# An eleventh buffer for expert units, and the slot pick of the first group ahead of the last unit

### What is the reference?

```python
logits = x @ phi                                # (1536, 32)
d = softmax over the tokens of logits
slot_input = (d.T @ x).reshape(8, 4, 512)
for e in range(8):
    h = np.maximum(slot_input[e] @ w1[e], 0.0)  # w1[e]: 512 x 1024
    slot_out[e] = h @ w2[e]                     # w2[e]: 1024 x 512
c = softmax over the slots of logits
return c @ slot_out.reshape(32, 512)
```

### What does the change do?

The ring gets an eleventh buffer, `wex`, over the first part of `x2`; the eleventh unit's load waits for `si_ready` in place of `ew_used`. What lay there moves: `hrel` and `hT` are split by group, the first group's stay, the second group's and `cT` lie over the buffer `wec1`, and `so` over `wec2`. The combination weights' transposes come after the sixth, seventh and eighth unit in place of the second, third and sixth, with ScalarE's copies in the same order, and swap banks 5 and 6. The first group's slots are picked ahead of the last unit (`LAST`), in place of after it.

```diff
-    NRING = NEARLY + NCK + NWEB + 1
+    NRING = NEARLY + NCK + NWEB + 2
...
-        hrel = sb("hrel", [P, NG, F2])
-        hT = sb("hT", [P, NG, KF2, P])
-        cT = sb("cT", [3 * SLOTS, NTILE, P], F32R)
+        wex = sb("wex", [P, KD * F2])
+        hrel0 = sb("hrel0", [P, F2])
+        hT0 = sb("hT0", [P, KF2, P])
...
-        wec = sb("wec", [P, NCK, KD * F2])
+        wec = [sb("wec0", [P, KD * F2])]
+        mid = ExitStack()
+        wec.append(sb("wec1", [P, KD * F2], F32, mid))
+        mid.close()
+        hrel1 = sb("hrel1", [P, F2])
+        hT1 = sb("hT1", [P, KF2, P])
+        cT = sb("cT", [3 * SLOTS, NTILE, P], F32R)
...
+        wec.append(sb("wec2", [P, KD * F2]))
...
-        so = hrel[:, 0, :].rearrange("p (g n) -> p g n", n=DM)
+        so = wec[2][:, 0:NG * DM].rearrange("p (g n) -> p g n", n=DM)
...
             sp.wait_ge(lg_ready, 1)
+            load_ew(sp, NRING - 2)
+            sp.wait_ge(si_ready, 1)
             load_ew(sp, NRING - 1)
             for L in range(NRING, len(EW)):
                 sp.wait_ge(ew_used, L - NRING + 1)
...
-            layer1(0)
-            layer1(1)
-            combination_transposed(0)
-            layer1(2)
-            combination_transposed(1)
-            layer1(3)
-            layer1(4)
+            def pick_slots(g):
+
+                pe.wait_ge(so_set, g + 1)
+                return pe.matmul(bank[7][0:96, :], pick[:, g, :, :], so[:, g, :], start=(g == 0), stop=(g == NG - 1))
+
+            for L in range(5):
+                layer1(L)
             turn(0)
             layer1(5)
+            combination_transposed(0)
+            layer1(6)
+            combination_transposed(1)
+            layer1(7)
             combination_transposed(2)
-            layer1(6)
-            layer1(7)
-            pe.wait_ge(cT_set, TH)
             layer2(8)
             turn(1)
-            for L in range(9, LAST + 1):
+            for L in range(9, LAST):
                 layer2(L)
-            for g in range(NG):
-                pe.wait_ge(so_set, g + 1)
-                last = pe.matmul(bank[7][0:96, :], pick[:, g, :, :], so[:, g, :], start=(g == 0), stop=(g == NG - 1))
+            pick_slots(0)
+            layer2(LAST)
+            last = pick_slots(1)
             last.then_inc(sf_ready, 1)
```

More of the change, by code:

```diff
@@ L101, in clustered_attention_rational_ffn_soft_moe @@
         xs.close()
-        hrel = sb("hrel", [P, NG, F2])
-        hT = sb("hT", [P, NG, KF2, P])
-        cT = sb("cT", [3 * SLOTS, NTILE, P], F32R)
-        beside = sb("beside", [P, KD * B * S - NG * F2 - NG * KF2 * P - NTILE * P])
+        wex = sb("wex", [P, KD * F2])
+        hrel0 = sb("hrel0", [P, F2])
+        hT0 = sb("hT0", [P, KF2, P])
+        assert KD * F2 + F2 + KF2 * P == KD * B * S
         phi_sb = sb("phi_sb", [P, KD, SLOTS])
@@ L148, in clustered_attention_rational_ffn_soft_moe @@
         web = sb("web", [P, NWEB, KD * F2])
-        wec = sb("wec", [P, NCK, KD * F2])
+        wec = [sb("wec0", [P, KD * F2])]
[5 more added lines that the diff above has]
+        cT = sb("cT", [3 * SLOTS, NTILE, P], F32R)
+        beside = sb("beside", [P, KD * F2 - F2 - KF2 * P - NTILE * P])
+        wec.append(sb("wec2", [P, KD * F2]))
+        assert NCK == 3
+        hrel, hT = (hrel0, hrel1), (hT0, hT1)
         assert KD * F2 == 2 * KD * TOK
@@ L271, in ew_buf @@
             if b_ < NEARLY + NCK:
-                return wec[:, b_ - NEARLY, :]
+                return wec[b_ - NEARLY][:, :]
             if b_ < NEARLY + NCK + NWEB:
                 return web[:, b_ - NEARLY - NCK, :]
-            return wet[:, :]
+            return wet[:, :] if b_ == NEARLY + NCK + NWEB else wex[:, :]
         def load_ew(sp, L, part=range(4)):
@@ L391, in combination_transposed @@
                 for c in range(NCH):
-                    last = pe.transpose(bank[5 + i_ % 2][0:96, c * P:(c + 1) * P], c3[:, i_, c, :].bitcast(F32), ident[:, :])
+                    last = pe.transpose(bank[6 - i_ % 2][0:96, c * P:(c + 1) * P], c3[:, i_, c, :].bitcast(F32), ident[:, :])
                 last.then_inc(cT_ready, 1)
@@ L412, in turn @@
                         last = pe.transpose(bank[3 + half][:, f * P:(f + 1) * P],
-                                            hrel[:, g, (4 * half + f) * P:(4 * half + f + 1) * P], ident[:, :])
+                                            hrel[g][:, (4 * half + f) * P:(4 * half + f + 1) * P], ident[:, :])
                     last.then_inc(hT_ready, 1)
@@ L419, in layer2 @@
                     pe.wait_ge(hT_set, 2 * (g + 1))
+                    pe.wait_ge(cT_set, 2 + g)
                 if L < LAST:
@@ L426, in layer2 @@
                         pe.wait_ge(last_in[j], 16)
-                    last = pe.matmul(bank[5 + g][32 * j:32 * j + 32, :], hT[:, g, 2 * c4 + f, 32 * j:32 * j + 32],
+                    last = pe.matmul(bank[5 + g][32 * j:32 * j + 32, :], hT[g][:, 2 * c4 + f, 32 * j:32 * j + 32],
                                      w[:, j, f, :], start=(c4 == 0 and f == 0), stop=(c4 == 3 and f == 1))
                 last.then_inc(ew_used, 1)
-            layer1(0)
-            layer1(1)
-            combination_transposed(0)
-            layer1(2)
-            combination_transposed(1)
-            layer1(3)
-            layer1(4)
+            def pick_slots(g):
[3 more added lines that the diff above has]
+                layer1(L)
             turn(0)
             layer1(5)
+            combination_transposed(0)
+            layer1(6)
+            combination_transposed(1)
+            layer1(7)
             combination_transposed(2)
-            layer1(6)
-            layer1(7)
-            pe.wait_ge(cT_set, TH)
             layer2(8)
             turn(1)
-            for L in range(9, LAST + 1):
+            for L in range(9, LAST):
                 layer2(L)
-            for g in range(NG):
-                pe.wait_ge(so_set, g + 1)
-                last = pe.matmul(bank[7][0:96, :], pick[:, g, :, :], so[:, g, :], start=(g == 0), stop=(g == NG - 1))
+            pick_slots(0)
+            layer2(LAST)
+            last = pick_slots(1)
             last.then_inc(sf_ready, 1)
@@ L476, in relu @@
                 for n1 in range(N1):
-                    act.activation(hrel[:, g, n1 * DM:(n1 + 1) * DM], H1[g][n1][:, :], ACT.Relu).then_inc(h1_set, 1)
+                    act.activation(hrel[g][:, n1 * DM:(n1 + 1) * DM], H1[g][n1][:, :], ACT.Relu).then_inc(h1_set, 1)
             def combination_out(i_):
@@ L481, in combination_out @@
                 act.copy(cT[:, i_ * NCH:(i_ + 1) * NCH, :],
-                         bank[5 + i_ % 2][0:96, :].rearrange("p (c n) -> p c n", n=P)).then_inc(cT_set, 1)
+                         bank[6 - i_ % 2][0:96, :].rearrange("p (c n) -> p c n", n=P)).then_inc(cT_set, 1)
+            relu(0)
             combination_out(0)
             combination_out(1)
-            relu(0)
+            relu(1)
             combination_out(2)
-            relu(1)
             for g in range(NG):
@@ L550, in vector_moe @@
                     dve.wait_ge(hT_ready, 2 * g + half + 1)
-                    dve.tensor_copy(hT[:, g, 4 * half:4 * half + 4, :].rearrange("p f n -> p (f n)"), bank[3 + half][:, :]).then_inc(hT_set, 1)
+                    dve.tensor_copy(hT[g][:, 4 * half:4 * half + 4, :].rearrange("p f n -> p (f n)"), bank[3 + half][:, :]).then_inc(hT_set, 1)
             dve.wait_ge(sf_ready, 1)
```

### Where does the old version spend its time?

How to read it: one execution, slowest core, us unless ns; L and a number is a source line. 1 busy time by engine, 2 the same in 40 slices (tenths; PEclk the granted TensorE clock), 3 DMA queues, 4 the chain that set the end, 5 groups by cost and what they waited for, 6 DMA issues and landing times.

```text
span 661.6 us, 8382 instructions
## 1 busy us (share of the span) xinstructions
PE 587.8 (89%) x2885; PEld 387.3 (59%) x2885; DVE 462.9 (70%) x778; ACT 354.7 (54%) x644; POOL 161.0 (24%) x106
## 2 busy tenths in 40 slices
PE   2385999999999999879899999999999999987974
PEld 1143555454555554534588788788888888863321
DVE  4274757575656566756799999999999999964103
ACT  4032656656656565556666666666666666631202
POOL 0021585857576757630000000000000000000000
PEclk9995999999999999999999999999999999998988
DMA  8997959494959292527067777775555855494995
GB/s 181 216 254 193 282 148 272 127 278 123 280 119 289 63 303 49 191 109 273 1 250 291 259 289 295 275 291 195 196 200 195 292 216 192 142 366 158 384 348 190
DMA packets 75882, 145.15 MB, mean 219 GB/s; under 512 B 31968, under 2 KB 42304, under 8 KB 69696
## 3 DMA queue, kind: packets, MB, share of 16 engines
q1 hardware_dynamic: 75840, 144.62, 68.5%
HBM read 101.81 MB, written 19.92 MB: 184 GB/s over the span
## 4 chain that ended last, share of the span: by engine, by line
PE 63%; DVE 20%; ACT 5%; DMA 4%; issue 4%; SPq 3%; DVEq 0%; ACTq 0%
PE bank L733 12%; PE bank L720 12%; PE bank L1014 11%; PE bank L1000 9%; PE bank L977 7%; DVE pmax L1242 2%; PE bank L401 2%; DVE hd L676 2%; DVE hd L679 2%; DVE gh L673 2%; DVE gl L682 2%; PE bank L933 2%; DVE hw L656 2%; SPq L777 2%; DMA wec<-in_moe_w_dram 2%
## 5 line engine op out<-in xcount | busy, mean ns | idle before, releaser
L1242 DVE TENSOR_REDUCE pmax<-bank 128x1 f32<-128x384 f32 x192 | 103.0, 555 | 73.6 <-PE bank L977 72.8
L1094 ACT ACTIVATE pr<-bank 128x384 f32<-128x384 f32 x192 | 90.1, 491 | 107.6 <-PE bank L1000 105.3
L720 PE MATMUL bank<-xhl,wr 128*128 128x512 f32 x576 | 138.5, 390 | 1.1 <-DMA wr<-w_kept_dram 1.0
L720 PEld LDWEIGHTS bank<-xhl,wr 128*128 128x128 f32 x576 | 107.8, 188 | 25.0 <-DMA wr<-w_kept_dram 2.0
L733 PE MATMUL bank<-wr,gh 128*128 128x512 f32 x384 | 118.3, 389 | 0.0
L885 POOL TENSOR_TENSOR psm<-pr,psm 128x768 f32<-128x768 f32 x52 | 94.8, 1824 | 45.2 <-ACT pr L1094 45.2
L1000 PE MATMUL bank<-ops 128*128 128x384 f32 x384 | 97.3, 351 | 0.2 <-DMA ops<-mrow 0.2
L977 PE MATMUL bank<-ops 128*128 128x384 f32 x192 | 77.5, 411 | 17.4 <-DVE pmax L1242 7.3
L1014 PE MATMUL bank<-pr,vn 128*64 128x384 f32 x384 | 83.0, 510 | 10.1 <-ACT ou L1100 10.1
L733 PEld LDWEIGHTS bank<-wr,gh 128*128 128x128 f32 x384 | 72.1, 188 | 14.9
L1000 PEld LDWEIGHTS bank<-ops 128*128 128x128 f32 x384 | 67.6, 190 | 20.4 <-issue 12.0
(11 more groups left out here) (157 smaller groups left out, 654.0 us busy)
## 6 DMA issues: line engine op xcount, KB each, us to landing
wr<-w_kept_dram SPq DMA_DIRECT2D x48, 1024.0 KB, 4.8
w_kept_dram<-wsplit SPq DMA_DIRECT2D x32, 512.0 KB, 4.4
wea<-in_moe_w_dram SPq DMA_DIRECT2D x32, 512.0 KB, 6.5
wec<-in_moe_w_dram SPq DMA_DIRECT2D x20, 512.0 KB, 6.4
ops<-hi SPq DMA_DIRECT2D x48, 192.0 KB, 5.3
wraw<-in_moe_w_in_dram SPq DMA_DIRECT2D x16, 256.0 KB, 5.3
wraw<-in_moe_w_out_dram SPq DMA_DIRECT2D x16, 256.0 KB, 5.3
web<-in_moe_w_dram SPq DMA_DIRECT2D x8, 512.0 KB, 7.2
```

What stands on the lines that cost most here:

```text
L720: last = pe.matmul(hbank[n % HB][:, :], wr[:, n % WR, 0, w_, kd * P:(kd + 1) * P], xhl[:, c, x_, kd, :], start=(i_ == 0), stop=(i_ == len( ...
L1094: act.activation(pr[:, n % PR, head, :], sbank[e % SR][:, 0:HALF], ACT.Exp, scale=SCALE).then_inc(exp_done, 1)
L1242: dve.tensor_reduce(pmax[:, idx // 2, idx % 2:idx % 2 + 1], mbank[n % 2][:, 0:HALF], AX.X, ALU.max).then_inc(mx_taken, 1)
```

### How fast was the old version?

| | |
|---|---|
| time, median of 3 | 666.57 us (665.25 to 667.4) |
| time of the profiled execution | 663.39 us |
| its span in the trace | 661.6 us |
| mean granted TensorE clock | 0.982 |
| PE busy | 587.8 us, 89% |
| DVE busy | 462.9 us, 70% |
| ACT busy | 354.7 us, 54% |
| POOL busy | 161.0 us, 24% |
| read from HBM | 101.81 MB |

### Faster or slower?

Faster: a run takes 0.71% less time than it did.

| | before | after |
|---|---|---|
| time, median | 667.4 us (11 runs, 663.0 to 671.01) | 662.23 us (11 runs, 660.54 to 667.09) |
| ratio, 95% interval | | 0.9929 (0.99 to 0.9959) |
| time of the profiled execution | 663.39 us | 663.35 us |
| its span | 661.6 us | 661.5 us |
| first expert matmul starts | 607.19 us | 610.23 us |

The change makes the kernel 0.4 to 1.0% faster: 4.7 us by the ratio, 2.7 to 6.7 us by its interval. The two profiled executions hide that: their spans are equal, because the stages ahead of the experts, whose computation is the same in both, took 3.0 us longer in the execution after. Eight traces of this study (the two here and six further on) start the first expert matmul anywhere from 607.19 to 614.41 us.

The account below looks back on a forecast made before the run. The prediction took waiting for expert weights as the bound, with TensorE the nearer limit after the change. 3.5 + 2.2 - 1.0 gave 4.7 us, cut to 4.3 for late pieces: 662.3 us, range 660.6 to 664.8.

Parts of the forecast that it names:

- The stream starts 4.2 us earlier: Expert weight loads: one of the last six starts at 604.80 us, no gap follows, and everything behind lands 4.2 us earlier.
- TensorE becomes the nearer limit and saves 3.5 us: Before the last two units: TensorE is idle only 3.45 us before 639.79 us, so about 3.5 us is saved there.
- The clock gives back 2.2 us: Last two units: without the wait, mostly at 2.4 GHz, some 5.1 us in place of 7.28 us, 2.2 us less.
- The pick costs 1 us and gives nothing: First group's pick ahead of the last unit: costs about 1 us, gives nothing back, since it ran during ScalarE's copy.
- The second and third terms: In the sum: 2.2 us saved by the last two units' higher clock, and 1.0 us lost to the moved pick.
- The slow case that was named: Last four units: TensorE, without slack, gets the low clock, adding 4 x 1.85 us, about 669.5 us; slower had chance 0.05.

### Why the time was forecast right, and three of its four reasons were not

**The main cause.** The last six of sixteen expert units, 2.1 MB each, stream in at about 387 GB/s and end last. Before, the DMA engines stood still while TensorE made the slot inputs (at most 16 GB/s from 603 to 610 us), since the eleventh unit waited for the first expert unit's buffer. The eleventh buffer lets the stream start 4.35 us earlier against the first expert matmul (1.98 us after it before, 2.37 us ahead of it now). With only this undone, all other edits kept, the kernel took 667.2 us, against 666.7 us before and 662.2 us (661.9 us when run again) with the change; the ratio to before is 1.001 (0.9985 to 1.0036). The gain of 4.7 us (2.7 to 6.7) is that shift, as far as it reaches the last landing: with the load at its old time TensorE got the last piece 38.0 us after the first expert matmul, and 35.0 and 34.2 us after it in two traces with the change. The stretch from that matmul to the last slot result, 43.2 us before, was 40.1 and 39.3 us in them.

**The stream starts 4.2 us earlier.** It held: 4.35 us between the issues, each against the first expert matmul. That everything behind it lands as much earlier held only in part: the last piece came 3.0 and 3.8 us earlier. The Trainium skill, DMA: Bandwidth & Descriptors, in the section Anatomy of one DMA — SWDGE (gpsimd) path, says that DMA engines do not wait on semaphores and that the wait is on the sequencer that issues. The traces agree: in the kernel before, the engines moved 0 GB/s at 607 to 609 us while SyncE waited for TensorE, with a buffer's worth of memory that nobody read.

**TensorE becomes the nearer limit and saves 3.5 us.** The limit failed, whatever the size. The prediction compared the shift with TensorE's one visible wait (3.45 us) and took the smaller. The last two units did start 2.4 and 3.7 us earlier in the two traces with the change (about 30.2 and 28.9 us after the first expert matmul, 32.6 us before). But in every traced version with the full loads TensorE waited for pieces within the last unit too; these waits are 0.2 to 0.3 us in the rows and easy to miss. From the last piece that TensorE waited for to the unit's end it was 1.90 to 1.92 us: in the changed kernel, with the first pick behind the last unit, with the last unit in the order of the others, with the eleventh load at its old time, and in the kernel before with four matmuls added in its wait. With half of the last load left out and as many matmuls, the last unit took 1.94 us in place of 4.31 us, and the stretch from the first expert matmul to the last slot result was 2.4 us shorter. So the landing is the limit after the change as well, and what counts is how much earlier the last piece lands.

**The clock gives back 2.2 us.** This failed too. The low clock was real (0.50 at 642 to 644 us, the level of 1.2 GHz, after TensorE had waited 3.45 us), but it cost next to nothing. With four added matmuls in the old wait the granted clock stayed at 1.00, and the last two units took 7.21 us in place of 7.28 us. In the kernel before, the last bytes moved before 644.6 us, the last piece was there at 645.0 to 645.2 us (an estimate from the other traces), and the last unit ended 1.9 to 2.1 us later, so the low clock can have cost 0.2 us at most. Nor is the 5.1 us forecast for the two units at 2.4 GHz what TensorE needs: with their data there they took 3.9 us (1.92 and 1.94 us, with half of the last load left out). The rest of the 7.21 us was waiting for pieces.

**The pick costs 1 us and gives nothing.** The price is right, 1.03 us in the chain, though the 1.96 us it was read from are four records of two matmuls and not four matmuls. But no cost of it shows at the end: with it behind the last unit, TensorE came to that unit about 1 us earlier and waited for the same piece. It gives 0.1 us: from the last unit's end to the last slot result it is 3.22 us with the pick ahead and 3.35 us without, in the traces of the changed kernel and of the one with the pick behind. Whole times don't set the two apart (662.2 and 660.6 us, intervals 0.99 to 0.9959 and 0.9887 to 0.9946).

**The sum.** 3.5 + 2.2 - 1.0, cut to 4.3, came near the 4.7 us partly by luck. The second and third terms have no counterpart of their own in the runs: the last two units with the pick between them were forecast at 6.1 us and took about 6.7 and 7.2 us in the two traces with the change, against 7.28 us before, as they ended with the last landing. One term was the right sum, the shift of the stream less what the stream loses on its way: 4.35 us at the first issue, 3.1 and 3.9 us in the stretch. The slow case that was named, the low level over the last four units (4 x 1.85 us more, which makes 669.7 us and not 669.5), is in neither trace of the changed kernel: the granted clock is 1.00 from 614 to 649 us in both. The step that went wrong is the one that looked at TensorE's idle time ahead of the last two units to find the slack, and not at when the last piece lands against the end.

What stays open: the two traces of the changed kernel have stretches of 40.1 and 39.3 us; in the first, the first expert unit ran at the low clock, so that the next load was issued 6.0 us after the eleventh unit's and not 4.36 us, and from the eleventh unit's issue to the last piece the stream took 37.3 us and not 36.5 us. With the pick behind it was 5.7 us and 36.9 us. That the later second load delays the stream fits these, but wasn't tried alone. Nor do the traces show why the whole times differ by 4.7 us and the stretches by 3.1 and 3.9 us; the interval holds both.

### What carries over to other kernels?

Where loads stream through a ring up to the end of a kernel, look for the windows in which the DMA engines stand still although some memory is already dead: starting one load there can move the end by up to the time that its issue moves (4.35 us here, of which 3.1 and 3.9 us arrived), as long as the last landing is what ends last. Before a wait or a low clock near the end is priced, take the time from the last piece's landing to the end of the work on it; if that is the same in all versions (1.90 to 1.92 us here), work ahead of it costs nothing. And compare stretches from a common event, not spans, when the stages ahead scatter by more than the change.

### What did the runs show of the hardware?

- The last expert's four matmul records take as long as a whole unit. Once the last piece was there, its four records took 1.90 to 1.92 us; the sixteen records of a unit whose data were all there took 1.94 us. The four experts write 32 output rows each. The Trainium skill, TensorE: Matmul & The Clock Gate, in the section Why this matters for your kernels (the row on small-M matmuls), says that matmuls whose outputs start at different groups of 32 partitions run at the same time; these rows agree. Whether the experts came in turn or together in the last unit, 1.9 us remained behind the last landing.
- A row of TensorE that looks busy can hold waits. In the changed kernel the last unit shows as one matmul row of 3.87 us, and the chain gives it to TensorE; with half of the bytes the same row is 1.94 us.
- The granted clock falls at different places in executions of equal code. In the changed kernel's first trace the granted clock was 0.54 and 0.60 at 610 to 614 us and the first five expert units took 10.43 us; in its second trace they took 8.79 us, and the clock was 1.00 from 611 to 649 us.
